# Attention before two feed-forward layers: scores of the next head pair first, transposes in one stretch, a second probability buffer

## The edit

- TensorE's list: the next pair's scores come right behind a pair's value products (from pair 1 on); all transposes of the pair follow in one stretch, and both halves of the tail's scores stand behind them.
- `prob` has two buffers by the parity of the pair, so that maxima no longer wait for transposes of the pair before.
- Three of the turned blocks use banks 0 and 1 among the scores, the ring has six members instead of eight, and the last pair's two last blocks use banks 0 and 1.
- GpSimd: only the first of two sums of the feature map stands ahead of `weigh` and `widen` (the row weights); the second sum and the high halves come behind them. The split of weight parts, one at every odd pair before, is at pairs 5, 7, 9, 11, 13, 14, 15, 15.
- VectorE: `to_x` and the first four maxima lead, then the four row steps, then the copy of the second block. ScalarE: three exponentials ahead of the first copy.
- Start: the gate's load is ahead of the second k and q, the gate's steps and both feature-map steps of pair 0 come earlier, the second pair's low q half is made on GpSimd, and there are six warming matmuls instead of five.
- Hand-over: ScalarE's four splits of the first tile stand behind the last copies; the first product waits for one chunk of `xlo` at a time.

```diff
-        prob = sb("prob", [P, 2, tri(FULL) * P], where=att)
+        prob = sb("prob", [P, 2, 2, tri(FULL) * P], where=att)
-        RING = [T_M1, T_M20, T_M30, T_M21, T_M31, T_TAIL, T_PHI, T_ROW]
+        RING = [T_M1, T_M20, T_M31, T_TAIL, T_PHI, T_ROW]
+        AMONG_SCORES = {T_M0: 0, T_M30: 1, T_M21: 0, T_REST: 3}
...
+        PARTS_AT = [5, 7, 9, 11, 13, 14, 15, 15]
         def parts_beside(p):
-            return range(2 * EARLY * p // NPAIR, 2 * EARLY * (p + 1) // NPAIR)
+            return [u for u, at in enumerate(PARTS_AT) if at == p]
... (GpSimd)
             for p in range(NPAIR):
                 if 0 < p < NPAIR - 1:
-                    phi_sums(p + 1)
-                if 0 < p < NPAIR - 2:
+                    phi_sum_1(p + 1)
+                weigh(p)
+                widen(p)
+
+                if 0 < p < NPAIR - 1:
+                    phi_sum_2(p + 1)
+                if p + 2 < NPAIR:
                     high_k(p + 2)
                     high_q(p + 2)
-                weigh(p)
-                widen(p)
... (ScalarE, start)
-            for c in range(2):
+            phi_part_1(0)
+            phi_part_2(0)
+            for c in range(6):
                 exps(0, c)
-            phi_part_1(0)
-            for c in range(2, 4):
+            act.wait_ge(lo_done, 3)
+            act.wait_ge(second_low, 1)
+            empty_first(0)
+            for c in range(6, NB):
                 exps(0, c)
... (VectorE)
+                if p and more:
+                    to_x(p - 1)
+                if more:
+                    for c in range(4):
+                        maximum(p + 1, c)
                 if p:
-                    rows(p, 0)
-                    rows(p, 1)
+                    for step in range(4):
+                        rows(p, step)
+                    empty_second(p)
... (TensorE)
             def room(p, u):
                 if u == T_M0:
-                    pe.wait_ge(s_read, NB * p + 5)
+                    if p == 0:
+                        pe.wait_ge(s_read, 5)
+                    else:
+                        pe.wait_ge(s_read, NB * (p + 1) + (3 if p + 1 < NPAIR else 0))
...
-                turn_both(p, T_M0, 0)
-                turn_both(p, T_M1, 1)
-
-                if p:
-                    turn_corner(p)
+                if p == 0:
+                    turn_both(0, T_M0, 0)
+                    turn_both(0, T_M1, 1)
                 if more:
                     for s in range(FULL):
                         score(p + 1, s)
-                if p == 0:
-                    turn_corner(p)
+                if p:
+                    turn_both(p, T_M0, 0)
+                    turn_both(p, T_M1, 1)
+                turn_corner(p)
                 turn_one(p, T_M30, 3, 0)
                 turn_one(p, T_M21, 2, 1)
-                if more:
-                    score_tail(p + 1, 0)
                 turn_one(p, T_M31, 3, 1)
                 turn_tail(p)
                 if more:
+                    score_tail(p + 1, 0)
                     score_tail(p + 1, 1)
```

More of the change, by code:

```diff
@@ L41, in build @@
     EARLY = 4
-    WARM = 5
+    WARM = 6
     NB = 2 * FULL + 1
@@ L149, in build, with ring @@
         T_M0, T_M1, T_M20, T_M30, T_M21, T_M31, T_TAIL, T_REST, T_PHI, T_ROW = range(TURNS)
-        RING = [T_M1, T_M20, T_M30, T_M21, T_M31, T_TAIL, T_PHI, T_ROW]
+        RING = [T_M1, T_M20, T_M31, T_TAIL, T_PHI, T_ROW]
+        AMONG_SCORES = {T_M0: 0, T_M30: 1, T_M21: 0, T_REST: 3}
         BY_ACT = [T_M0, T_M20, T_M30, T_M31, T_TAIL, T_REST, T_PHI, T_ROW]
         BY_DVE = [T_M1, T_M21]
-        def ring(u):
+        LAST_BANK = {T_PHI: 0, T_ROW: 1}
+        LAST_PRIOR = {T_PHI: T_M21, T_ROW: T_M30}
+        def ring(p, u):
+            if p == NPAIR - 1 and u in LAST_BANK:
+                return ps[:, LAST_BANK[u], :]
             if u in RING:
                 return ps[:, 4 + RING.index(u) % 2, :]
-            return ps[:, 2 if u == T_M0 else 3, :]
+            return ps[:, 2 if p == 0 and u == T_M0 else AMONG_SCORES[u], :]
         def emptied(p, u):
@@ L162, in emptied @@
             q, v = g // len(RING), RING[g % len(RING)]
+            if p == NPAIR - 1 and u in LAST_PRIOR:
+                q, v = p, LAST_PRIOR[u]
             if v in BY_ACT:
@@ L266, in _ @@
             load_q(0)
+            for e in range(2):
+                sp.dma_start(braw[e * D:(e + 1) * D], bN[e:e + 1, :].broadcast_to([D, 12])).then_inc(b_in, 16)
             load_k(1)
             load_q(1)
-            for e in range(2):
-                sp.dma_start(braw[e * D:(e + 1) * D], bN[e:e + 1, :].broadcast_to([D, 12])).then_inc(b_in, 16)
             load_n(0)
@@ L341, in phi_sums, with phi_sum_2 @@
                 nc.gpsimd.tensor_tensor(both[:], qn[p % 2][:], both[:], ALU.add).then_inc(phi_sum, 1)
+            def phi_sum_2(p):
+                both = phir[p % 3]
                 pool.wait_ge(phi_sum, 2 * p + 1)
@@ L471, in empty_first @@
                 nc.scalar.copy(probT[:, :, 0, 0:P],
-                               ring(T_M0)[:, 0:2 * P].rearrange("p (e n) -> p e n", e=2)).then_inc(ev_act, 1)
+                               ring(p, T_M0)[:, 0:2 * P].rearrange("p (e n) -> p e n", e=2)).then_inc(ev_act, 1)
             def empty_tail(p):
@@ L476, in empty_tail @@
                 nc.scalar.copy(probT[:, :, 0:FULL, MAIN:S],
-                               ring(T_TAIL).rearrange("p (j e n) -> p e j n", j=FULL, e=2)).then_inc(ev_act, 1)
+                               ring(p, T_TAIL).rearrange("p (j e n) -> p e j n", j=FULL, e=2)).then_inc(ev_act, 1)
             def empty_rest(p):
@@ L505, in _ @@
                 made_here = p + 2 if p else 1
-                empty_first(p)
-                if made_here < NPAIR:
+                if p == 0:
+                    phi_part_1(1)
+                    empty_main(0, T_M20, 2, 0)
+                    empty_main(0, T_M30, 3, 0)
+                    phi_part_2(1)
+                elif made_here < NPAIR:
                     phi_part_1(made_here)
-                empty_main(p, T_M20, 2, 0)
-                if made_here < NPAIR:
                     phi_part_2(made_here)
                 if more:
-                    exps(p + 1, 0)
-                    exps(p + 1, 1)
-                empty_main(p, T_M30, 3, 0)
+                    for c in range(3):
+                        exps(p + 1, c)
+                if p:
+                    empty_first(p)
                 if more:
-                    exps(p + 1, 2)
                     exps(p + 1, 3)
-                else:
-                    split_x(0, 0, 0)
-                    split_x(0, 0, 1)
+                if p:
+                    empty_main(p, T_M20, 2, 0)
+                    empty_main(p, T_M30, 3, 0)
+                if p and more:
+                    exps(p + 1, 4)
                 empty_main(p, T_M31, 3, 1)
                 empty_tail(p)
-                if not more:
-                    split_x(0, 0, 2)
-                    split_x(0, 0, 3)
-                if more:
-                    exps(p + 1, 4)
+                if p == 0:
+                    exps(1, 4)
                 empty_rest(p)
@@ L531, in _ @@
                 empty_row(p)
+                if not more:
+                    for k_ in range(KC):
+                        split_x(0, 0, k_)
                 if more:
@@ L627, in maximum @@
                 if m < FULL:
-                    over, dst = mask[:, D + MAIN + P - n:], prob[:, e, tri(m) * P:tri(m) * P + n]
+                    over, dst = mask[:, D + MAIN + P - n:], prob[:, p % 2, e, tri(m) * P:tri(m) * P + n]
                 else:
@@ L684, in empty_second @@
                 nc.vector.tensor_copy(probT[:, :, 0:2, P:2 * P],
-                                      ring(T_M1).rearrange("p (e j n) -> p e j n", e=2, j=2)).then_inc(ev_dve, 1)
+                                      ring(p, T_M1).rearrange("p (e j n) -> p e j n", e=2, j=2)).then_inc(ev_dve, 1)
             def to_x(p):
@@ L712, in _ @@
             nc.vector.tensor_copy(gcols[:, :, 2 * FULL], gate[:, 0, 2 * PAIRS:]).then_inc(gate_step, 1)
+            low_k(1)
+            dve.wait_ge(made, 6)
+            for c in range(NB):
+                maximum(0, c)
+            dve.wait_ge(second_low, 1)
+            dve.sem_inc(lo_done, 1)
+            empty_second(0)
             dve.wait_ge(made, 14)
@@ L715, in _ @@
                 more, more2 = p + 1 < NPAIR, p + 2 < NPAIR
+                if p and more:
+                    to_x(p - 1)
+                if more:
+                    for c in range(4):
+                        maximum(p + 1, c)
                 if p:
-                    rows(p, 0)
-                    rows(p, 1)
+                    for step in range(4):
+                        rows(p, step)
+                    empty_second(p)
+                if not more:
                     to_x(p - 1)
-                    empty_second(p)
-                else:
-                    empty_second(0)
+                if p == 0:
```

(39 more changed lines are left out.)

55 lines of the change are left out of this document (23 added, 32 removed).

## The computation

```python
scores = scale * np.matmul(q, k.transpose(0, 1, 3, 2))          # (4, 8, 576, 576), causal
a = np.exp(scores - scores.max(-1, keepdims=True))
a /= a.sum(-1, keepdims=True) + 1e-09
local = np.matmul(a, v)
q_p = phi(q)                                                    # elu(q) + 1
mem_out = einsum('bhsd,bhde->bhse', q_p, M_prev) / (einsum('bhsd,bhd->bhs', q_p, z_prev)[..., None] + 1e-06)
attn = g * mem_out + (1 - g) * local                            # g = sigmoid(beta), by head
x = attn.transpose(0, 2, 1, 3).reshape(2304, 512)
h = x @ w_in                                                    # 512 -> 2048
x = np.where(h >= 1, h, np.where(h <= -1, 0.0, (h + 1) ** 2 / 4)) @ w_out
h = x @ w_in2
out = (h / (1 + np.exp(-h))) @ w_out2
```

## Where the time went without the edit

| | before |
|---|---|
| median of 3 runs | 992.27 us |
| the profiled execution, its time | 993.43 us |
| its span | 991.3 us |
| mean granted TensorE clock | 0.997 |
| PE (TensorE matmul) busy | 979.2 us (99%) |
| DVE (VectorE) busy | 481.1 us (49%) |
| ACT (ScalarE) busy | 385.1 us (39%) |
| POOL (GpSimd) busy | 288.7 us (29%) |

### One profiled run, no edit

How to read it: one execution, slowest core, us unless ns; L and a number is a source line. 1 busy time by engine, 2 the same in 40 slices (tenths; PEclk the granted TensorE clock), 3 DMA queues, 4 the chain that set the end, 5 groups by cost and what they waited for, 6 DMA issues and landing times.

```text
span 991.3 us, 14109 instructions
## 1 busy us (share of the span) xinstructions
PE 979.2 (99%) x5466; PEld 816.2 (82%) x5466; DVE 481.1 (49%) x945; ACT 385.1 (39%) x847; POOL 288.7 (29%) x305
## 2 busy tenths in 40 slices
PE   7999999999999999999999999999999999999998
PEld 5778878788888888888888998888888888888897
DVE  6999999756344434434444664323322232222232
ACT  6988888723222323322222333322222232222232
POOL 6999999799100000000000699000000000000000
PEclk8999999999999999999999999999999999999999
DMA  6545555134100000000000243001000100100010
GB/s 195 149 148 154 160 161 149 45 111 118 32 1 1 0 1 1 1 1 1 1 1 0 76 128 106 1 1 43 1 1 1 43 0 1 43 1 1 1 43 22
DMA packets 38401, 48.10 MB, mean 49 GB/s; under 512 B 3264, under 2 KB 21696, under 8 KB 38336
## 3 DMA queue, kind: packets, MB, share of 16 engines
q1 hardware_dynamic: 38336, 47.20, 15.8%
HBM read 42.47 MB, written 4.72 MB: 48 GB/s over the span
## 4 chain that ended last, share of the span: by engine, by line
PE 90%; DVE 4%; ACT 3%; POOL 1%; issue 1%; DMA 1%; SPq 0%; POOLq 0%
PE ps L987 25%; PE ps L989 25%; PE ps L988 25%; PE ps L919 4%; PE ps L864 3%; PE ps L834 2%; DVE glo L769 1%; PE ps L939 1%; ACT prob L458 1%; PE ps L846 1%; DVE prob L633 1%; PE ps L889 1%; ACT act_t L548 1%; PE ps L905 1%; PE ps L912 1%
## 5 line engine op out<-in xcount | busy, mean ns | idle before, releaser
L987 PE MATMUL ps<-xhi,W 128*128 128x512 f32 (+1 forms) x640 | 235.5, 368 | 0.0
L988 PE MATMUL ps<-xlo,W 128*128 128x512 f32 (+1 forms) x640 | 235.5, 368 | 0.0
L989 PE MATMUL ps<-xhi,W 128*128 128x512 f32 (+1 forms) x640 | 235.4, 368 | 0.0
L769 DVE TENSOR_TENSOR glo<-act_t,ghi 128x512 fp32r<-128x512 f32 (+1 forms) x160 | 119.8, 749 | 223.6 <-ACT ghi L556 223.6
L556 ACT CAST ghi<-act_t 128x512 fp32r<-128x512 f32 (+1 forms) x160 | 92.5, 578 | 235.1 <-PE ps L989 212.4
L323 POOL CAST W<-stage 128x512 fp32r<-128x512 f32 x64 | 51.6, 806 | 304.3 <-PE ps L989 301.1
L987 PEld LDWEIGHTS ps<-xhi,W 128*128 128x128 f32 x640 | 120.6, 188 | 20.6
L988 PEld LDWEIGHTS ps<-xlo,W 128*128 128x128 f32 x640 | 120.6, 188 | 20.6
L989 PEld LDWEIGHTS ps<-xhi,W 128*128 128x128 f32 x640 | 120.6, 188 | 20.0
L548 ACT ACTIVATE act_t<-act_t,half_col 128x512 f32<-128x512 f32 (+1 forms) x80 | 54.5, 681 | 187.5 <-DVE act_t L762 187.5
L987 PE MATMUL ps<-ghi,W 128*128 128x512 f32 (+1 forms) x320 | 118.1, 369 | 0.3
(11 more groups left out here) (111 smaller groups left out, 1347.1 us busy)
## 6 DMA issues: line engine op xcount, KB each, us to landing
stage<-in_moe_w_in SPq DMA_DIRECT2D x32, 256.0 KB, 2.8
stage<-in_moe_w_out SPq DMA_DIRECT2D x32, 256.0 KB, 2.6
vn<-in_vN SPq DMA_DIRECT2D x16, 320.0 KB, 4.7
qraw<-in_qT SPq DMA_DIRECT2D x15, 320.0 KB, 3.2
qn<-in_qN SPq DMA_DIRECT2D x16, 288.0 KB, 4.0
zb<-in_zN SPq DMA_DIRECT2D x32, 144.0 KB, 3.6
out_x<-ostage SPq DMA_DIRECT2D x17, 256.0 KB, 2.0
kraw<-in_kT SPq DMA_DIRECT2D x15, 288.0 KB, 2.8
```

Source lines behind the costliest of these rows:

```text
L769: nc.vector.tensor_tensor(glo[:, f % SLOTS, 0:TN[tile]], a, ghi[:, f % SLOTS, 0:TN[tile]].bitcast(F32), ALU.subtract).then_inc(glo_done, 1)
L987: nc.tensor.matmul(dst, w_lo_, x_hi_, start=first, stop=False)
L988: nc.tensor.matmul(dst, w_hi_, x_lo_, start=False, stop=False)
L989: return nc.tensor.matmul(dst, w_hi_, x_hi_, start=False, stop=last)
```

## A guess before measuring

TensorE was taken to bound the attention stage, so only waits could be won: 1.2 us at the start, 0.8 us by weight parts, 0.4 us in steady pairs, 2.4 us off, giving 989.9 us (986.5 to 993.5 us, 8 times in 10).

## Measured

Change in run time: -0.46%.

The changed kernel takes 987.84 us (median of five runs, 987.38 to 988.13), 4.4 us less than the 992.27 us of the kernel before: ratio 0.9954, 95% interval 0.9940 to 0.9969. Five later runs of it gave 988.52 us (987.90 to 990.01), ratio 0.9959 (0.9946 to 0.9973). The profiled execution of the first set took 987.38 us beside a span of 985.2 us, 6.1 us under the span before. Two runs at the two ends account for the difference to 4.4 us: that of before, 993.43 us, was longer than its median, and this one was the fastest of its kernel.

The account below looks back on a forecast made before the run.

Parts of the forecast that it names:

- What bounds the stage: Attention stage: TensorE sets the time; only waits can be won, some 0.4 us in every second pair and a few microseconds at the start.
- The start: Start of the kernel: a shorter copy wait, set against exponentials pushed back behind the feature map, net 1.2 us off.
- The wait of 2.0 us for ScalarE's copy: Start: the third score group's one long wait, 2.0 us for ScalarE's copy, should shrink.
- The waits for exponentials: Start: TensorE's wait of 0.8 us for an exponential may shrink.
- The 1.2 us charged for exponentials behind the feature map's load: Start, pair 0: feature-map steps wait for a load at 9.69 us, pushing back about 1.2 us of ScalarE work.
- The step that failed: Steady pairs: second buffer and earlier row weights give back about the few tenths that later copies and shorter ring may cost.
- The weight parts: Attention pairs: parts of pairs 1 and 3 move to the last two pairs, 2 x 0.41, 0.8 us off.
- The steady pairs: Steady attention pairs: five keep a split; costs and gains of the new order about balance, 0.4 us off over all.
- The strongest way to the other side: Attention stage: transposes in one stretch each wait for a full engine's copy, 0.3 us more in 14 pairs, giving 994.5 us.

## Review

### Why the prediction was right, and where it was too small

It forecast 989.9 us, 2.4 us off, and 987.84 us were measured, 4.4 us off: the direction and the range held, the size was too small by nearly half.

**The main cause.** Two things carry the gain: about 3 us come ahead of the second pair's memory products, and about 1.5 us behind them (pairs are counted from 0, so the second is pair 1).

The larger one is a start that is shorter and is kept. In the traces the second pair's memory products begin at 33.27 us instead of 37.91 us; about 3 of these 4.6 us are left when the two profiled runs are set against their medians. Three parts are in it: the edits of the start, the early copies of pair 0, and GpSimd's new list. With the edits of the start alone the kernel took 991.86 us against 992.45 us beside it; with the early copies of pair 0 in addition, 991.57 us against 992.43 us. Pair 0 then came 3.3 us sooner than in the trace before, but the pair behind it took 13.91 us instead of 12.37 us, because GpSimd's row weights for pair 1 began only at 31.87 us, behind two sums and two halves of later pairs; in the changed kernel they began at 27.98 us. With these row weights moved ahead, and two sums moved to VectorE, that pair took 11.21 us, though the next then took 16.10 us and the kernel 993.93 us. Undone one at a time in the changed kernel, and compared at the same mean clock, one late copy in the start cost 1.6 us (990.62 us over all its runs) and GpSimd's old list for two pairs 1.8 us (990.31 us).

The smaller one lies behind pair 1: 158.08 us from there to pair 15 became 156.65 us. The weight parts left the early pairs, where the old placement in the changed kernel took 1.67 us more (158.32 us), and the last interval is 1.35 us shorter; the new order made the other pairs slower and took part of this back.

**What bounds the stage.** The prediction said that TensorE is the limit of the attention stage, that no matmul is removed, and that only waits can be won. That held: pairs in a stretch without a weight part fell from 11.2 to 11.0 or 11.1 us and no further.

**The start: too small in the sum.** It was put at 1.2 us off net, and about 3 us were measured. The wait of 2.0 us for ScalarE's copy did go. The waits for exponentials, 0.8 us before, did not shrink (two groups of 0.7 us after). The 1.2 us charged for exponentials behind the feature map's load were not lost in the trace after: the load let ScalarE begin at 7.96 us and not at 9.69 us, and the last exponential began at 13.90 us instead of 14.45 us. That was in part luck: in a second trace of the changed kernel ScalarE began at 9.48 us. And the clock's fall, visible before as 0.50 between 14 and 20 us, was not in the sum. For the kernel before it was right to leave it out, since filling TensorE's gaps kept the clock up and gave 992.26 against 992.45 us. In the changed kernel time and clock go together: 987.4 to 988.0 us with a mean clock of 1.000, 988.1 to 989.0 us with 0.998, and 990.0 us with 0.996, though 1.5 us of that last one are its late load. No run kept the clock up there with matmuls in the gaps, so how much is the clock and how much a late load isn't shown. Nor does a late load alone bring the fall: in the trace of another kernel ScalarE began at 9.55 us, and the clock stayed at 1.00 through the start.

**The step that failed** is that GpSimd's earlier row weights were counted only as a few tenths in the steady pairs. They matter most in pair 1: with the start and the copies early but GpSimd's list as before, GpSimd worked without a gap from 17.92 us until it had made the row weights of pair 1, and the kernel gained only 0.9 us; in the changed kernel its old list for two pairs cost 1.8 us. By which wait differs: in the old order TensorE waited for the row weights themselves, in the changed one for 0.78 us on VectorE's copy, behind a row step that ran beside GpSimd's sum. A saving at the front was added to the sum, without asking which engine would hold up the next pair.

**The weight parts** were put at 0.8 us, as two pairs at 0.41 us. In the old order that is what they are worth (0.87 us). In the new one they are worth 1.67 us, because there a part costs more: a pair with one takes 11.82 us, the next one 11.28 us, and a pair in a stretch without parts at most 11.08 us.

**The steady pairs** were put at 0.4 us off, with the copies behind the row steps costing a few tenths and the second buffer giving them back. With the old placement the new order took 1.86 us more from pair 1 to pair 14 (150.34 against 148.48 us), and only the last interval, 7.98 against 9.60 us, brought that back to 0.24 us slower. The last pair stood in the sum with nothing; before, its transposes waited twice for 0.35 us, after not at all. That the weight parts and the steady pairs together came out near their 1.2 us (1.43 us measured from pair 1 to pair 15) is luck: one term was half of what it became, the other had the wrong sign.

The strongest way to the other side was that every late transpose waits for a copy, 0.3 us in each of 14 pairs, which would have given 994.5 us. It came in part: TensorE waits 0.46 us where a weight part shifts GpSimd's sum onto the row step (1.09 us instead of 0.17 us), and pairs without such a collision have no such wait.

**What stays open.** The three parts of the start overlap and were not all undone together, so their shares don't add up to the 4.4 us; by how much the early load of `qn` in the first trace is owed to the new order of loads was not isolated either. No run shows why the end of the wait on the first load differs by 1.5 us between two runs of the same kernel. And which edit shortened the last pair was not isolated.

### What to carry to other kernels

A lead at the start is worth something only if the engine that bounds the next unit of work comes forward with it: follow the second unit, not the first, before adding the gain. Fill-in work such as weight splitting costs what the tightest engine of its stretch makes of it, so place it where an engine has idle time, and price it again after the order has changed. On GpSimd's list put what the next consumer waits for ahead of what is needed a pair later, and follow its list for two units more: doing it for one pair alone in the old order, with two sums moved to VectorE, took 993.93 us against 992.24 us. Before a second engine's long operations, look whether they will run beside short steps that others wait for.

### What the runs showed of the hardware that was not expected

- TensorE's granted clock in the start differs from run to run of one kernel. The changed kernel's ten runs had 987.38 to 988.04 us with a mean of 1.000, 988.13 to 989.01 us with 0.998 and 990.01 us with 0.996; in the kernel before the spread of the clock made no difference (a median of 992.36 us for the runs under 0.999, 992.51 us for the others).
- A VectorE `tensor_tensor` on 9 elements per partition took 1.09 us beside a GpSimd `tensor_tensor` of 1.42 us that had begun 0.36 us before it, and ended with it; alone it took 0.17 us.
- The first load of `qn` let ScalarE begin at 7.96 us in one run and at 9.48 us in another of the same kernel, and between 7.96 and 9.55 us in the eight traces in which ScalarE's list begins with it.
